# Reordered instructions between the attention stage and the first expert layer

### What is the reference?

```python
def _attn_ref(q, k, v):                  # 4 x 8 heads, 576 positions, 64 wide
    scores = scale * np.matmul(q, k.transpose(0, 1, 3, 2))
    scores = np.where(masks, scores, -1e9)       # 32 keys: plain or every fourth
    attn = np.exp(scores - np.max(scores, axis=-1, keepdims=True))
    attn = attn / (np.sum(attn, axis=-1, keepdims=True) + 1e-09)
    return np.matmul(attn, v)

def _moe_ref(x, w_gate, w_val, w_out, rms_g):    # x 2304 x 512, inner width 1536
    xn = x / np.sqrt(np.mean(x * x, axis=-1, keepdims=True) + 1e-06) * rms_g
    g = xn @ w_gate
    return g * (1.0 / (1.0 + np.exp(-g))) * (xn @ w_val) @ w_out

# _moe2_ref: a router with 8 rounds of row and column scaling, then
# out += P[:, e] * (np.maximum(x @ w1[e], 0) @ w2[e]) for e in range(8)
```

### What does the change do?

The same instructions are issued in another order on four engines. On ScalarE the high part of B11 is made ahead of the exponentials of step 15, and the high parts of B22 and T4 ahead of the copies of step 15's turned exponentials and, for T4, behind one copy of a product; one upper part of the second gate weights moves behind a copy of a product. On VectorE the row sums of step 14 move behind the low part of B11, and one sum of squares behind the low part of T4. On GpSimd the fourth operand sum (T4) moves ahead of the division of step 15, and the low part of the output weights behind the sums of the second gate weights. On TensorE the second mean of squares moves from behind P5 to behind C11 of the third chain, two products later.

```diff
@@ -607,14 +607,14 @@
                         nc.gpsimd.tensor_tensor(second, upper[:, :, left], second, ALU.subtract).then_inc(x2_sum_ready, 1)
 
             squares_of(STEPS - 5)
-            leave_out(0)
             pool.wait_ge(xn_ready, DC)
             sum_x2(0, (0,))
             normalise(STEPS - 2)
             sum_x2(0, (2,))
+            sum_x2(0, (3,))
             normalise(STEPS - 1)
-            sum_x2(0, (3,))
             sum_gate(1)
+            leave_out(0)
             for t in range(STEPS - 4, STEPS):
                 squares_of(t)
             nc.gpsimd.memset(route_w[:], 0.0).then_inc(pool_step, 1)
@@ -838,7 +838,7 @@
                     product(a, b, bank, n in (P1, P5), x_slot, w_slot)
                     if isinstance(q, int) and q == 0:
                         last_steps(n)
-                    elif isinstance(q, int) and q == 2 and n == P5:
+                    elif isinstance(q, int) and q == 2 and n == C11:
                         mean_squares(1)
 
             def open_columns(bank):
@@ -1140,6 +1140,7 @@
                     upper_out(0)
             copy_turned(STEPS - 3, 0)
             copy_turned(STEPS - 3, 1)
+            split_x2(0, X_FIRST[:1])
             exps(STEPS - 1, 0, TILES)
             copy_turned(STEPS - 3, 2)
 
@@ -1202,18 +1203,18 @@
                     copy_p5(2 * k)
                     copy_u2(2 * k, GATE_BANK)
                 else:
-                    split_x2(0, X_FIRST[:3])
+                    split_x2(0, X_FIRST[1:3])
                     act.wait_ge(xn_ready, 2 * DC)
                     seed(0, GATE_BANK)
                     split_x2(0, X_FIRST[3:4])
                     copy_p5(0)
                     for part in range(THIRDS):
                         copy_turned(STEPS - 2, part)
-                    split_x2(0, X_FIRST[4:5])
+                    split_x2(0, X_FIRST[4:6])
                     copy_u2(0, GATE_BANK)
+                    split_x2(0, X_FIRST[6:])
                     for part in range(THIRDS):
                         copy_turned(STEPS - 1, part)
-                    split_x2(0, X_FIRST[5:])
                 if k == 1:
                     root(1)
                 gate_silu(k, 0)
@@ -1223,7 +1224,7 @@
                 for n in range(1, 4):
                     gate_silu(k, n)
                 if k + 1 < UNITS1:
-                    for part in range(3):
+                    for part in range(3 if k else 2):
                         upper_gate(k + 1, part)
                 else:
                     act.wait_ge(prod_ready, OPS * (CHAINS1 - 1))
@@ -1236,6 +1237,8 @@
                     act.wait_ge(hidden_ready, 4 * k)
                 seed(2 * k + 1, VAL_BANK)
                 copy_p5(2 * k + 1)
+                if k == 0:
+                    upper_gate(1, 2)
                 copy_u2(2 * k + 1, VAL_BANK)
                 if k:
                     upper_out(k)
@@ -1432,7 +1435,6 @@
             write_x(STEPS - 4)
             normalise(0, (0, 1))
             normalise(1, (0, 1))
-            sum_rows(STEPS - 2)
             normalise(1, (2, 3))
 
             def sum_c22(q, bank):
@@ -1490,7 +1492,9 @@
                     last = nc.vector.tensor_tensor(lo, raw, hi.bitcast(F32), ALU.subtract)
                 last.then_inc(w1_ready, 1)
 
-            leave_x2(0, X_FIRST[:2])
+            leave_x2(0, X_FIRST[:1])
+            sum_rows(STEPS - 2)
+            leave_x2(0, X_FIRST[1:2])
             dve.wait_ge(x2_sum_ready, 1)
             dve.wait_ge(xn_ready, DC + HALF_D)
             nc.vector.tensor_tensor(first_sum[:, 1, :, :], acc1[:, HALF_D:DC, TS:PAIR], first_sum[:, 0, :, :], ALU.subtract
@@ -1501,9 +1505,8 @@
             sum_rows(STEPS - 1)
             leave_x2(0, X_FIRST[3:5])
             write_x(STEPS - 2)
-            leave_x2(0, X_FIRST[5:6])
+            leave_x2(0, X_FIRST[5:])
             add_squares_of(STEPS - 5)
-            leave_x2(0, X_FIRST[6:])
             for k in range(UNITS1):
                 if k == 1:
                     dve.wait_ge(squares_ready, (PAIRS - 1) * B)
```

### Where does the old version spend its time?

The page is one execution under the profiler, slowest core; times in us unless marked ns, Lnnn a source line. Parts: engine busy times, 40 slices in busy tenths (PEclk is TensorE's granted clock), DMA queues, the critical chain, the costliest instruction groups (busy, mean ns, idle before and its releaser), DMA issues.

```text
span 2060.6 us, 31129 instructions
## 1 busy us (share of the span) xinstructions
PE 2022.6 (98%) x11382; PEld 1853.7 (90%) x11382; DVE 1357.0 (66%) x2082; ACT 798.3 (39%) x1558; POOL 620.4 (30%) x598
## 2 busy tenths in 40 slices
PE   8899999999999999999999999999999999999999
PEld 6689999999999899899899899999988998998997
DVE  6877877777757655555555555554557777777776
ACT  5654545555533233233323323323333343343342
POOL 5754445354311211211211211212214333333331
PEclk9999999999999999999999999999999999999999
DMA  9601212222110110110110110110112211211211
GB/s 226 160 22 62 81 61 65 72 62 63 41 42 21 42 42 20 41 41 20 41 41 20 41 40 21 41 36 25 42 41 103 82 61 61 81 62 61 77 66 62
DMA packets 85577, 117.66 MB, mean 57 GB/s; under 512 B 5121, under 2 KB 56833, under 8 KB 85505
## 3 DMA queue, kind: packets, MB, share of 16 engines
q1 hardware_dynamic: 85504, 116.69, 18.1%
HBM read 111.95 MB, written 4.72 MB: 57 GB/s over the span
## 4 chain that ended last, share of the span: by engine, by line
PE 92%; DVE 4%; issue 2%; POOL 1%; ACT 0%; DMA 0%; SPq 0%; DVEq 0%; POOLq 0%; ACTq 0%
PE ps L809 15%; PE ps L811 15%; PE ps L810 15%; PE ps L800 15%; PE ps L799 15%; PE ps L798 15%; PE ps L698 1%; PE ps L715 1%; DVE act_lo L1469 1%; PE ps L730 1%; DVE x L1408 0%; DMA q_pad<-qT 0%; POOL expo L498 0%; DVE row_max L1326 0%; DVE acc L1585 0%
## 5 line engine op out<-in xcount | busy, mean ns | idle before, releaser
L809 PE MATMUL ps<-x,w_hi 128*128 128x384 f32 x1848 | 625.7, 339 | 11.0 <-DVE y_c L1442 3.0
L811 PE MATMUL ps<-x,w_lo 128*128 128x384 f32 x1848 | 622.6, 337 | 0.0
L810 PE MATMUL ps<-x,w_hi 128*128 128x384 f32 x1848 | 621.7, 336 | 0.0
L1585 DVE SCALAR_TENSOR_TENSOR acc<-ps,prob,acc 128x512 f32<-128x512 f32 x528 | 383.1, 747 | 168.9 <-PE ps L800 168.9
L798 PE MATMUL ps<-w_hi,h_hi 128*128 128x512 f32 x1152 | 449.7, 390 | 4.2 <-DVE acc L1585 4.2
L800 PE MATMUL ps<-w_hi,h_lo 128*128 128x512 f32 x1152 | 450.6, 391 | 0.0
L799 PE MATMUL ps<-w_lo,h_hi 128*128 128x512 f32 x1152 | 450.3, 391 | 0.0
L809 PEld LDWEIGHTS ps<-x,w_hi 128*128 128x128 f32 x1848 | 349.5, 189 | 22.9 <-issue 6.2
L1442 DVE TENSOR_TENSOR y_c<-ps,y_c 128x384 f32<-128x384 f32 x132 | 73.5, 557 | 440.9 <-PE ps L811 440.9
L1079 ACT ACTIVATE ps<-ps 128x384 f32<-128x384 f32 x132 | 62.7, 475 | 753.8 <-PE ps L811 753.6
L810 PEld LDWEIGHTS ps<-x,w_hi 128*128 128x128 f32 x1848 | 349.5, 189 | 2.5
(11 more groups left out here) (147 smaller groups left out, 2308.0 us busy)
## 6 DMA issues: line engine op xcount, KB each, us to landing
w_raw<-w SPq DMA_DIRECT2D x128, 512.0 KB, 4.3
w_raw<-w_gate SPq DMA_DIRECT2D x18, 512.0 KB, 5.2
val_raw<-w_val SPq DMA_DIRECT2D x18, 512.0 KB, 3.6
w_raw<-w_out SPq DMA_DIRECT2D x18, 512.0 KB, 3.9
v_t<-v_win SPq DMA_DIRECT2D x16, 432.0 KB, 7.1
k_t<-kT SPq DMA_DIRECT2D x16, 288.0 KB, 7.6
q_pad<-qT SPq DMA_DIRECT2D x32, 144.0 KB, 8.1
result<-acc SPq DMA_DIRECT2D x5, 768.0 KB, 3.9
```

Of the source, the lines that this page charges most:

```text
L809: nc.tensor.matmul(dst, hi, x_hi, start=(opens and c == 0), stop=False, skip_group_check=True)
L810: nc.tensor.matmul(dst, hi, x_lo, start=False, stop=False, skip_group_check=True)
L811: last = nc.tensor.matmul(dst, lo, x_hi, start=False, stop=(c == HALF_D - 1), skip_group_check=True)
L1585: nc.vector.scalar_tensor_tensor(out=o, in0=y, scalar=weight, in1=o, op0=ALU.mult, op1=ALU.add).then_inc(o_free, 1)
```

### How long did it take before?

| what | value |
|---|---|
| median of 3 runs | 2063.74 us (2056.92 to 2064.76) |
| the profiled execution's own time | 2062.44 us |
| its span | 2060.6 us |
| TensorE busy (PE) | 2022.6 us, 98% |
| VectorE busy (DVE) | 1357.0 us, 66% |
| ScalarE busy (ACT) | 798.3 us, 39% |
| GpSimd busy (POOL) | 620.4 us, 30% |
| chain that ended last | PE 92%, DVE 4%, issue 2%, POOL 1% |
| mean granted TensorE clock | 0.993 |

### What was expected?

TensorE was taken as the limit over the whole span, waiting for VectorE and ScalarE between 96 and 135 us. The terms -1.4 - 1.5 + 0.5 - 0.8 = -3.2 us gave 2060.5 us, range 2055 to 2065 us.

### Did it help?

Run time stayed within half a per cent, down by 0.21%.

The changed kernel takes 2057.9 us (median of 21 runs, 2052.55 to 2060.99), the kernel before 2062.59 us beside it (21 runs, 2056.92 to 2067.08). The ratio is 0.9979, with a 95% interval of 0.9972 to 0.9985: 4 to 5 us faster, 0.2% (3 to 6 us by the interval). On a second chip the same program gave 0.9979 (0.9968 to 0.9990) again.

The account below looks back on a forecast made before the run.

Parts of the forecast that it names:

- The first product starts 1.4 us earlier.: Head of the first chain on TensorE: first product near 100.2 instead of 101.66 us, a term of -1.4 us.
- Both of its terms: Before the first product: B11's low part ready some 2.5 us earlier, the last attention product about 0.9 us later.
- These 1.4 us and 1.5 us at the end of the first chain add up to 2.9 us.: First chain: the earlier first product, -1.4 us, plus most of the 1.83 us wait at 118.39 us gone, -1.5 us.
- 0.5 us are given back, by the division on GpSimd and the late gate weights on ScalarE.: Step 15's division later on GpSimd, second gate weights later on ScalarE with VectorE waiting for them: +0.5 us.
- The wait of 0.8 us at the second mean goes.: Second mean at 131.48 us: TensorE's wait for the add of squares is gone two products later, -0.8 us.
- The half clock behind the mean stays, since the same 24 short records remain.: Behind the second mean: granted clock expected to stay at 0.50, with no term in the sum.

### Why was the prediction right in its range and wrong in its sum?

A chain here is seven block products that make one tile; its first product needs the operand B11, its last, C21, waits for a sum that stands on VectorE behind the low part of the last operand, T4. "The front" is everything that was reordered ahead of the second chain; the other part of the change is the second mean of squares, moved two products later.

The main cause of the 4 to 5 us is the reordered front. With the second mean put back in its old place the kernel was still faster, ratio 0.9982 (0.9972 to 0.9992), medians 2057.72 against 2059.7 us; with the mean's move alone it was not, ratio 0.9996 (0.9987 to 1.0006), 2060.35 against 2059.7 us. The gain comes for the smaller part as shorter waits, about 1.5 us in the trace, and for the larger part, by what is left and by the clock, as TensorE time that is not spent at half clock, about 3 us: the mean granted clock over the runs rose from 0.9930 to 0.9951 on one chip, which is 0.0021 x 2057 = 4.3 us of TensorE time at most, and 3 us by the measured 1.4 us for each 0.001. That the front is the main cause is shown by the pair of runs; the split into waits and clock is worked out from traces and from the clock on record; why the new order keeps the clock higher is not shown.

- **The first product starts 1.4 us earlier.** Right: 1.40 us, counted from the first mean (17.76 to 16.36). Both of its terms were slightly too large: the low part of B11 ended 2.2 us earlier and not 2.5, and the last attention product came 0.7 us later and not 0.9.
- **These 1.4 us and 1.5 us at the end of the first chain add up to 2.9 us.** Wrong: C21 starts 2.16 us earlier, and the early B11 adds nothing to it. With B11's part alone the first product came 1.63 us earlier and C21 at the same time as before (34.55 against 34.49 us); with the rest of the front alone C21 came 2.93 us earlier. The path to C21 with the early B11 runs over the row sums of step 14, GpSimd's divisions and operand sums and the last low parts on VectorE. It does not gain when TensorE begins earlier, and with B11's low part ahead of the row sums it ends 0.7 us later. This is the step that failed first: I added a gain at the head of a chain to a gain at its tail, where the tail had its own releaser.
- **0.5 us are given back, by the division on GpSimd and the late gate weights on ScalarE.** Mis-sized and put down to the wrong instruction: 1.5 us came back (2.16 to 0.63 us), most of it as a new wait of 1.27 us at C21 of the second chain. With the gate weights' part back in its old place it stayed at 1.3 us. With the low part of the first output weights, 2.4 us on GpSimd, put behind the squares it fell to 0.2 us. In its old place this instruction held up GpSimd's first operand sum by 0.5 us; the change moved it into the middle of what VectorE waits for, and the prediction had no term for it, though the change names it.
- **The wait of 0.8 us at the second mean goes.** Right in the trace: 0.84 us gone, and 2.57 us instead of 3.29 us for its records. Timed alone it isn't seen (0.9996, with an interval that reaches 0.9987).
- **The half clock behind the mean stays, since the same 24 short records remain.** Wrong for the changed kernel, in both its profiles: the windows from 132 to 140 us show 1.00, where before 0.50 stood from 134 to 140, and this is 3.2 us. But it isn't the mean's place alone that ends it: with the mean's move alone the clock fell to 0.50 behind it for some 7 us. Nor is a wait ahead of the mean enough to explain it: with that wait taken out of the kernel before the clock fell for 3 to 4 us, and with waits of 0.6 us (the changed kernel, the mean delayed) and 0.4 us (B11's part alone) it did not, while with 0.4 to 0.5 us in the two kernels with the front's other parts and the mean in its old place it did. Two variants of the changed kernel, one instruction moved in each, fell for 3 to 4 us. These are single profiles, and the stretch comes and goes. What can be said is the mean over the runs: 0.993 for the kernel before, with the mean's move alone and with the rest of the front alone; 0.9945 to 0.9952 with the whole new front. In between lie B11's part alone (0.9938) and the kernel before with only its last add of squares made earlier (0.9942, each +- 0.0005), so that the front need not be the only order that raises it.

The Trainium skill's page "TensorE: Matmul & The Clock Gate", section "What's actually happening", says that the watching behind the clock is free-running, not reset when a kernel starts, and that the number of matmuls at the low clock varies between runs of one kernel. The trace agrees as far as it goes: two profiles of one program had half-clock stretches of different length at 100 us.

So the shorter waits were forecast at -3.2 us and came out at -1.5 us, and the clock was forecast at zero and came out near -3 us. That the sum came near the measured -4 to -5 us is luck: the two errors offset each other. The range, 10 us wide, would have held without the clock's share, too (2062.59 - 1.5 = 2061.1 us).

### What carries over to other kernels?

A gain at the head of a chain counts only if nothing later in that chain has a releaser of its own: follow the last operand back, here T4 over GpSimd and VectorE, before adding terms. When a cheap instruction is moved out of the way on an engine "with room", look at what stands behind its new place: 2.4 us on an engine that is 30% busy became a wait of 1.27 us on TensorE, nearly all of which went when the instruction was put behind what VectorE waits for. And where effects are near 0.2%, one profile of each kernel is not enough to blame a clock stretch on an instruction: compare the mean clock of many runs, and run each part alone.

### What did the runs show of the hardware?

- Half-clock time is not cost by itself. Two profiles of the changed kernel differed in the clock from 100 to 104 us (0.50 and 0.73) and by nothing at line 755, since VectorE and GpSimd set the pace there. Behind the second mean, where TensorE has no waits, before took 13.25 us and after, with the two products added, 7.96 + 2.08 = 10.04 us: about 7 us at half clock cost 3.2 us.
- The same instruction on GpSimd took 0.73 us before, while VectorE was idle, and 1.45 us after, next to VectorE's low part of B22:

```profile
112.44 1.01 DVE L1411 TENSOR_TENSOR x<-acc,x 128x768 fp32r<-128x768 f32 x1
112.60 1.45 POOL L516 TENSOR_TENSOR w_sum<-w_raw 128x256 f32<-128x256 f32 x1
```

The Trainium skill's page "SBUF — State Buffer", section "SBUF: two separate sides", says that a VectorE instruction with two inputs in SBUF and a GpSimd instruction take one pair of ports in turn, each for a whole instruction. The rows above agree: the GpSimd sum ends 0.6 us behind the VectorE one. VectorE pays in the same way. Its two low parts of the second gate weights took 1.03 us before, with GpSimd idle, and 1.97 us after, around a square of GpSimd, which took 1.46 us for its usual 1.15:

```profile
122.00 1.03 DVE L1379 TENSOR_TENSOR w_lo<-w_raw,w_hi 128x512 fp32r<-128x512 f32 x2 [1.32 <-ACT w_hi L1022]
...
122.75 1.97 DVE L1382 TENSOR_TENSOR w_lo<-w_raw,w_hi 128x512 fp32r<-128x512 f32 x2
122.98 1.46 POOL L510 TENSOR_TENSOR square<-acc 128x576 f32<-128x576 f32 x1 [0.94 <-DVE sumsq L1364]
```

So where the change brought instructions of the two engines together, each of them became slower; these 0.9 us stand on the path to the new wait at C21 of the second chain. With the output weights' low part moved behind the squares the pair took 1.03 us again.
